# Starting the mixture of experts with the fifth expert, on rows that two thirds of the tokens have filled

## The chip, the cores and the metric

The kernel runs on one core of a Trainium2 chip. The metric is the device time in microseconds (us), the median of several runs. The core has TensorE (PE in the profile, its weight loads PEld), VectorE (DVE), ScalarE (ACT), GpSimd (POOL) and SyncE (SP). SP, ACT and POOL also issue DMAs: the trace calls their queues q1 (SP), q10 (ACT) and q0 (POOL).

## What is computed

Three layers in a row over N = 4 x 576 = 2304 tokens of 512 values, in float32:

```python
scores = scale * q @ k.T, masked to the last 64 positions; attn = softmax(scores); x = attn @ v
do_compute = x @ w_skip > 0                      # the other tokens pass unchanged
e_idx = argmax(x @ w_gate, axis=1)               # one of E = 8 experts for each token
gate_w = softmax(x @ w_gate)[e_idx]
y = gate_w * (relu(x @ w1[e]) @ w2[e])           # w1: 8 x 512 x 1024, w2: 8 x 1024 x 512
x[do_compute] += y
h = x @ w_in;  out = (h * clip(h + 3, 0, 6) / 6) @ w_out      # 512 -> 2048 -> 512
```

One expert's w1 is 2 MiB (2.1 MB), and its w2 too. With the inputs of the timed runs, the counts of routed tokens for experts 0 to 7 are 62, 83, 153, 108, 291, 101, 35 and 59. Of the fifth expert's 291 tokens (expert number 4), 198 are among the first 1536 tokens.

## The kernel before

**Attention and routing.** 18 token tiles of 128 tokens run through attention. VectorE decides the routing in groups of three tiles (`choose`, `assign`, `count`, `place`), and the last group in `count_and_place`. Each finished tile is written by an indirect DMA of POOL (`scatter(T)`) to `x_rows` in DRAM. Every expert has a region of R rows there, from R0 + e * R on. Tokens of the first NTS = 12 tiles that skip the experts go to rows that are packed at the front, and those of the last MT = 6 tiles keep rows of their own.

**The expert stage.** It works on tiles of ET = 64 rows, so the eight experts need 1, 2, 3, 2, 5, 2, 1 and 1 tiles, 17 in all. The tile counts are known only at run time: VectorE writes running sums of them to `tbl`, and each engine reads them with `first_bounds` and loops (`Fori`) inside an unrolled loop over the experts (`expert_tiles`). SP loads the rows of a tile into the single buffer `xin` (`load_rows`, two DMAs of 65 KB); PE transposes them (L929), ACT copies them to `xeT`, PE multiplies by w1 (L960, 128 matmuls), ACT applies relu to four pieces (L1216), PE multiplies by w2 (L972, 32 matmuls), DVE adds (L1656), and POOL scatters the result (L722). In its code PE transposes tile g+1 between L960 and L972 of tile g. The load of tile g+2 waits for that transpose (`s_xet`) and for DVE's copy `xmid` of tile g+1. So a load has about the length of one tile to land.

**Weights.** w1 and w2 have three buffers each, used in turn (e % 3). SP issues w1(0), w2(0) and w1(1) at the end of attention, POOL issues w1(2), and ACT all the others in its own instruction stream, behind the relus of the expert whose buffers they take:

```python
if e + 2 < NE:
    sc.wait_ge(s_y, end)            # expert e is done
    load_w2(sc, e + 2, ...)
if e + 3 < NE:
    load_w1(sc, e + 3, ...)
```

**Before the first tile.** SP loads the first rows only when all 18 scatters have landed (`s_scat`) and the first two paddings too (`s_pad0`; a padding writes 64 neutral rows behind an expert's last token). PE meanwhile runs `idle_turns`, matmuls of 8 on a constant tile, and waits.

**The last layer** starts with transposes of `x_rows` (L988) when the expert stage is over. SP issues its first weights (`load_w_in(0)`, `load_w_out(0)`, `load_w_in(1)`, `load_w_out(1)`, 512 KB each) when its loop comes to the experts with places 4, 5, 6 and 7 in the sequence.

Of the kernel before, what the change touches and what calls it, by code (L numbers as in the profile page):

```python
# [5 lines left out]
def attention_moe_mlp_kernel(nc, q, k, v, moe_w_skip, moe_w_gate, moe_w1, moe_w2,  # L6
# [17 lines left out]
    N = B * S  # L24
    NE, _, F = moe_w1.shape
    F2 = moe2_w_in.shape[1]
    P = 128
# [17 lines left out]
    ET = W  # L45
    R = N + ET
    R0 = N + ET
# [13 lines left out]
    with ctx:  # L61
        def sb(name, shape, dt=fp32):
            return ctx.enter_context(nc.sbuf_tensor(name, shape, dt))

        def sem(name):
            return ctx.enter_context(nc.semaphore(name))
# [124 lines left out]
        early = sb("early", [P, NE])  # L191
        needed = sb("needed", [P, 1], i32)

        bank = [ctx.enter_context(nc.psum_tensor(f"bank{i}", [P, 512], fp32)) for i in range(6)]
# [42 lines left out]
        s_place = sem("s_place")  # L237
        s_scat = sem("s_scat")
        s_cnt = sem("s_cnt")
        s_first = sem("s_first")  # L240
# [3 lines left out]
        s_pad0 = sem("s_pad0")  # L244
        s_pad = sem("s_pad")
        s_padp = sem("s_padp")
# [44 lines left out]

        XT0, XM0, YC0, HC0, YS0 = 1, 1, 1, 4, 16

# [16 lines left out]
        def load_w1(eng, e, signal):  # L310
            eng.dma_start(w1s[e % 3][:, :, :], moe_w1[e].rearrange("(c p) f -> p c f", p=P)).then_inc(signal, 16)

        def load_w2(eng, e, signal):
            eng.dma_start(w2s[e % 3][:, :, :], moe_w2[e].rearrange("(c p) f -> p c f", p=P)).then_inc(signal, 16)

# [140 lines left out]
        def pad_rows(eng, experts):  # L456

            eng.wait_ge(s_const, 1)
            eng.wait_ge(s_cnt, 1)
            return [(e, eng.value_load(cnti[0:1, e:e + 1], min_val=0, max_val=N)) for e in experts]  # L460

# [38 lines left out]
        def _(sp):  # L500
# [25 lines left out]
            load_w2(sp, 0, s_wp2[0])  # L526
            load_w1(sp, 1, s_wp1[1])

# [14 lines left out]
            def load_w_out(it):  # L543
# [3 lines left out]
                sp.dma_start(wor[it % 2][:, :, :], halves[:, :, it % FP, :]).then_inc(s_wor[it % 2], 16)  # L547

            sp.wait_ge(s_tbl, 1)
            for e, first, end in expert_tiles(sp, first_bounds(sp)):  # L550
                if e == 0:

                    sp.wait_ge(s_scat, 16 * NT)
                    sp.wait_ge(s_pad0, 16 * 2)
                elif e == 2:
                    sp.wait_ge(s_pad, 16 * 2)
                elif e == 4:
                    sp.wait_ge(s_padp, 16 * (NE - 5))
                    sp.wait_ge(s_yst, YS0)
                    load_w_in(0)  # L560
                elif e == 5:
                    load_w_out(0)
                elif e == 6:
                    load_w_in(1)
                elif e == 7:
                    load_w_out(1)
                with sp.Fori(0, end - first) as t:
                    g = first + t
                    row = t * ET + (R0 + e * R)
# [48 lines left out]
        def _(pool):  # L618
# [45 lines left out]
            def scatter(T):  # L664
                pool.wait_ge(s_pos, T // GT + 1)
                pool.indirect_dma_start(out=x_rows, out_offset=bass.IndirectOffsetOnAxis(ap=pos[:, T:T + 1], axis=0),
                                        in_=xall[:, T, :, :].rearrange("p h c -> p (h c)"), in_offset=None,
                                        bounds_check=R0 + NE * R - 1, oob_is_err=False).then_inc(s_scat, 16)

# [38 lines left out]

            pads = pad_rows(pool, range(4, NE))
            pool.wait_ge(s_tbl, 1)  # L710

            bounds = first_bounds(pool)
            pool.wait_ge(s_scat, 16 * NT)
            padding(pool, pads[-1:], s_yst)
            padding(pool, pads[:-1], s_padp)
            pool.wait_ge(s_xin, 64)
            load_w1(pool, 2, s_wsoft)
            for e, first, end in expert_tiles(pool, bounds):
                with pool.Fori(0, end - first) as t:
                    pool.wait_ge(s_yc, first + t + 1 + YC0)  # L720
# [20 lines left out]
        def _(pe):  # L741
# [349 lines left out]
        def _(sc):  # L1091
# [116 lines left out]
            take_xe()  # L1208
            padding(sc, pads[2:], s_pad)
            load_w2(sc, 1, s_wp2[1])  # L1210
            for e, first, end in expert_tiles(sc, bounds):
# [16 lines left out]
                if e + 2 < NE:  # L1228
                    sc.wait_ge(s_y, end)
                    fixed(sc)  # L1230
                    if e == 0:
                        sc.wait_ge(s_scat, 16 * NT)
                    load_w2(sc, e + 2, s_wp2[(e + 2) % 3])
# [164 lines left out]
        def _(dve):  # L1398
# [138 lines left out]
            for T in range(NT - 1):  # L1537
# [22 lines left out]
                if T % GT == 2 and T >= 2 * GT + 2:  # L1560
# [32 lines left out]
            then(dve.tensor_tensor(cnts[:, :], cb[:, GS, :], base0[:, :], ALU.subtract))  # L1593
            then(dve.tensor_tensor_scan(routed[:, :], one8[:, :], cnts[:, 0:NE], 0.0, ALU.mult, ALU.add))
# [3 lines left out]
            then(dve.tensor_scalar(shift[:, :], routed[:, :], 2.0, 0.0, ALU.mult, ALU.add))  # L1598
            then(dve.scalar_tensor_tensor(out=early[:, :], in0=first_row[:, 0:NE], scalar=float(MT * P), in1=ntl1[:, :],
                                          op0=ALU.is_lt, op1=ALU.mult))  # L1600
            then(dve.tensor_reduce(first_row[:, NE:NC], early[:, :], axis=AX.X, op=ALU.add))
            dve.tensor_copy(needed[:, :], first_row[:, NE:NC]).then_inc(s_first, 1)
# [35 lines left out]
            for e, first, end in expert_tiles(dve, bounds):  # L1638
                with dve.Fori(0, end - first) as t:
# [10 lines left out]
                    dve.tensor_copy(yo[:, DH:HW], xres[:, DH:HW])  # L1650
                    dve.scalar_tensor_tensor(out=yrow[:, :], in0=xres[:, FLAG:FLAG + 1], scalar=shift[:, e:e + 1],
                                             in1=xres[:, ROW:ROW + 1], op0=ALU.mult, op1=ALU.add)
# [180 lines left out]
```

## Time and profile before

| | |
|---|---|
| median of 3 runs | 672.84 us (672.44 to 673.65) |
| profiled execution, its time | 670.56 us |
| span in its trace | 668.6 us |
| PE busy | 636.6 us, 95% of the span |
| first expert matmul / last layer's first transpose | 132.25 us / 274.00 us |

The span runs from the first to the last instruction, and the profiled time is 1.96 us longer. Times of rows are microseconds from the span's start. A row of a timeline gives start, length, engine, line, operation and tiles, and in brackets how long the engine had been idle and what ended that.

### The profile page before, as it was taken

The page shows a single profiled execution, that of the slowest core. Times are in us where ns is not written, and L with a number is a line of the kernel's source. Part 1 is how long each engine was busy: PE and PEld are TensorE (multiplying, and loading weights), DVE is VectorE, ACT ScalarE, POOL GpSimd, SP SyncE. Part 2 cuts the span into 40 slices and gives each one's busy share as a digit, 9 for nine tenths or more (in the row PEclk, how much of TensorE's full clock was granted, in tenths as well). Part 3 has the DMA queues.
Part 4 walks back from the last instruction along what each step waited for, and adds up shares of the span by engine and source line. Part 5 has one row for each costly group of instructions (what it writes and reads, how often), then busy time and mean ns, then how long its engine had stood idle before and what let it go on. Part 6 is the DMA issues. An engine that isn't in the chain of part 4 may idle for free.

```text
span 668.6 us, 17218 instructions
## 1 busy us (share of the span) xinstructions
PE 636.6 (95%) x6494; PEld 554.9 (83%) x6494; DVE 395.3 (59%) x1063; ACT 321.3 (48%) x674; POOL 88.7 (13%) x152
## 2 busy tenths in 40 slices
PE   7899986689999999999999999999999999999998
PEld 6788874577777888898899998889888988888896
DVE  3677875301111112597776678777777788777743
ACT  4799884011111123564545456654445575444433
POOL 4333542411111111200000002100000021000000
PEclk8999998899999999999999999999999999999999
DMA  9877849599598159722222222622222233222102
GB/s 165 182 163 170 198 133 394 188 337 336 182 309 285 63 182 337 228 67 80 79 80 64 64 63 59 211 79 80 80 63 64 64 110 111 64 63 64 33 0 95
DMA packets 113154, 93.41 MB, mean 140 GB/s; under 512 B 61820, under 2 KB 88960, under 8 KB 113088
## 3 DMA queue, kind: packets, MB, share of 16 engines
q1 hardware_dynamic: 96656, 54.00, 29.5%
q10 hardware_dynamic: 12496, 26.11, 11.4%
q0 software_dynamic: 3936, 12.43, 5.0%
q8 instruction: 41, 0.67, 0.4%
q14 instruction: 25, 0.20, 0.1%
HBM read 80.08 MB, written 12.84 MB: 139 GB/s over the span
## 4 chain that ended last, share of the span: by engine, by line
PE 87%; DMA 5%; DVE 3%; issue 2%; ACT 1%; ACTq 1%; another core or an unknown queue 1%; SPq 0%; DVEq 0%
PE bank L1059 30%; PE av L1001 27%; PE bank L960 9%; PE av L972 8%; DMA xin<-x_rows 4%; PE av L815 3%; PE bank L771 2%; PE bank L831 2%; PE bank L756 2%; DVE sm L1424 1%; PE av L929 1%; PE bank L861 1%; PE av L988 1%; PE bank L846 1%; DMA kraw<-in_k 1%
## 5 line engine op out<-in xcount | busy, mean ns | idle before, releaser
L1059 PE MATMUL bank<-o_hi,g_lo 128*128 128x512 f32 x288 | 114.1, 396 | 0.0
L1059 PE MATMUL bank<-o_hi,g_hi 128*128 128x512 f32 x288 | 113.9, 395 | 0.0
L1059 PE MATMUL bank<-o_lo,g_hi 128*128 128x512 f32 x288 | 113.5, 394 | 0.0
L1001 PE MATMUL av<-xc_hi,w_hi 128*128 128x384 f32 x344 | 89.5, 341 | 0.0
L1001 PE MATMUL av<-xc_hi,w_lo 128*128 128x384 f32 x344 | 88.3, 337 | 0.0
L1001 PE MATMUL av<-xc_lo,w_hi 128*128 128x384 f32 x344 | 88.2, 337 | 0.0
L1720 DVE TENSOR_TENSOR g_lo<-act,g_hi 128x384 fp32r<-128x384 f32 x96 | 53.3, 556 | 43.6 <-ACT g_hi L1292 40.4
L960 PEld LDWEIGHTS bank<-xeT,w1s 128*64 128x64 f32 x2176 | 69.8, 140 | 9.2 <-issue 6.9
L960 PE MATMUL bank<-xeT,w1s 128*64 128x64 f32 x2176 | 71.7, 225 | 4.8 <-issue 3.7
L1292 ACT CAST g_hi<-act 128x384 fp32r<-128x384 f32 x96 | 49.4, 515 | 51.4 <-DVE act L1713 49.4
L1001 PEld LDWEIGHTS av<-xc_hi,w_hi 128*128 128x128 f32 x344 | 63.0, 188 | 13.2 <-DVE act L1713 0.9
L1216 ACT ACTIVATE hT<-bank 128x128 f32<-128x128 f32 x68 | 18.8, 277 | 108.7 <-PE bank L960 101.9
L1282 ACT ACTIVATE rel<-hq,half 128x384 f32<-128x384 f32 x60 | 37.0, 617 | 70.4 <-DVE hq L1706 70.4
L1059 PEld LDWEIGHTS bank<-o_hi,g_lo 128*128 128x128 f32 x288 | 54.0, 188 | 13.0
L1001 PEld LDWEIGHTS av<-xc_lo,w_hi 128*128 128x128 f32 x344 | 62.6, 188 | 0.1
L972 PE MATMUL av<-w2s,hT 128*64 128x256 f32 x544 | 62.5, 382 | 0.0
L1001 PEld LDWEIGHTS av<-xc_hi,w_lo 128*128 128x128 f32 x344 | 62.4, 188 | 0.0
L1059 PEld LDWEIGHTS bank<-o_lo,g_hi 128*128 128x128 f32 x288 | 54.3, 188 | 6.5
L1059 PEld LDWEIGHTS bank<-o_hi,g_hi 128*128 128x128 f32 x288 | 54.0, 188 | 6.2
L972 PEld LDWEIGHTS av<-w2s,hT 128*64 128x64 f32 x544 | 38.0, 137 | 19.6 <-issue 2.7
L1104 ACT ACTIVATE pr<-sm,mx 128x128 f32<-128x128 f32 x144 | 45.7, 396 | 2.3 <-DVE mx L1424 2.1
L1713 DVE SCALAR_TENSOR_TENSOR act<-rel,hq 128x384 f32<-128x384 f32 x60 | 33.5, 558 | 16.7 <-ACT rel L1282 15.1
(177 smaller groups left out, 919.5 us busy)
## 6 DMA issues: line engine op xcount, KB each, us to landing
w2s<-in_moe_w ACTq DMA_DIRECT2D x7, 2048.0 KB
wor<-in_moe_w_out SPq DMA_DIRECT2D x24, 512.0 KB, 3.7
w1s<-in_moe_w ACTq DMA_DIRECT2D x5, 2048.0 KB, 16.8
wir<-in_moe_w_in SPq DMA_DIRECT2D x24, 256.0 KB
wir<-in_moe_w_in SPq DMA_DIRECT2D x48, 128.0 KB
qraw<-in_q SPq DMA_DIRECT2D x36, 128.0 KB
vnow<-in_v SPq DMA_DIRECT2D x36, 128.0 KB
kraw<-in_k SPq DMA_DIRECT2D x34, 128.0 KB
```

Of the source, the lines that this page charges most:

```text
L756: last = pe.transpose(dst[:, pi * P:(pi + 1) * P], src[:, 2 * pi:2 * pi + 2, :].rearrange("p h d -> p (h d)"), ident[:, :])
L815: last = pe.matmul(av[x * W:(x + 1) * W, h // HP, at0:at0 + VW], prT[T % 2][:, h, x * W:(x + 1) * W], (vnow if x else vprev)[:, T % 3, h, ...
L960: last = pe.matmul(bank[m % 4][x * W:(x + 1) * W, (f % 2) * ET:(f % 2 + 1) * ET], w1s[e % 3][:, c, cols:cols + W], xeT[:, c % 2, c // 2, : ...
L972: last = pe.matmul(bank[6][x * ET:(x + 1) * ET, 0:DH], hT[:, f, :], w2s[e % 3][:, f, x * DH:(x + 1) * DH], start=(f == 0), stop=(f == FC - 1))
L1001: last = pe.matmul(into[:, 0:GN], a[it % 2][:, W_AT[w], c, :], b[:, X_AT[x], c, :], start=(n == 0 and fresh), stop=(n == 3 * XQ * len(pair ...
L1059: last = pe.matmul(bank[tile][:, :], a[c][:, i * P:(i + 1) * P], b[it % 2][:, units(it)[c], :], start=(p == 0 and c in (0, 2) and n == 0), ...
L1104: last = sc.activation(pr[T % 2][:, h, :], sm[:, h, :], ACT.Exp, scale=-1.0, bias=mx[T % 2][:, h:h + 1])
L1216: sc.activation(hT[:, 2 * m:2 * m + 2, :], bank[m % 4][:, 0:2 * ET].rearrange("p (f s) -> p f s", f=2), ACT.Relu).then_inc(s_hc, 1)
L1282: sc.activation(rel[n % 2][:, :], quarter(it, c), ACT.Relu, scale=1.0 / 6.0, bias=half[:, :]).then_inc(s_rel, 1)
L1292: sc.copy(g_hi[c][:, :], act[n % 2][:, :]).then_inc(s_ghi, 1)
L1713: dve.scalar_tensor_tensor(out=act[n % 2][:, :], in0=rel[n % 2][:, :], scalar=1.0, in1=quarter(it, c), op0=ALU.min, op1=ALU.mult).then_inc ...
L1720: dve.tensor_tensor(g_lo[c][:, :], act[n % 2][:, :], g_hi[c][:, :].bitcast(fp32), ALU.subtract).then_inc(s_glo, 1)
```

## The change

The sequence of experts becomes 4, 5, 6, 7, 0, 1, 2, 3 (`SEQ`); places 0 to 7 of that sequence take over the roles that the numbers 0 to 7 had for buffers, semaphores and waits. The tile counts by place are then 5, 2, 1, 1, 1, 2, 3 and 2. DVE works out after the twelfth tile how many tiles of the first expert are already full (`whole`), and SP loads these when the first twelve scatters have landed (`s_scat4`); for the rest of that expert's tiles it waits until POOL has seen the last six scatters and the paddings (`s_ready`). POOL takes over ACT's paddings, and issues those of places 2 to 7 between the first and the second expert. w1(1) moves from SP to ACT. PE runs fewer `idle_turns` and transposes the first tile before it reads the table.

```diff
+        SEQ = [(n + NE // 2) % NE for n in range(NE)]
         def load_w1(eng, e, signal):
-            eng.dma_start(w1s[e % 3][:, :, :], moe_w1[e].rearrange(...)).then_inc(signal, 16)
+            eng.dma_start(w1s[e % 3][:, :, :], moe_w1[SEQ[e]].rearrange(...)).then_inc(signal, 16)
@@ SP
             load_w2(sp, 0, s_wp2[0])
-            load_w1(sp, 1, s_wp1[1])
+            sp.sem_inc(s_ready, RD0)
+            sp.wait_ge(s_whole, 1)
+            later = sp.value_load(whole[0:1, 0:1], min_val=RD0 + 1 - TMAX, max_val=RD0 + 1)
+            sp.wait_ge(s_scat4, 16 * NTS)
+            sp.wait_ge(s_ready, later)
+            fixed(sp)
+            load_rows(slice(R0 + SEQ[0] * R, R0 + SEQ[0] * R + ET))
             sp.wait_ge(s_tbl, 1)
             for e, first, end in expert_tiles(sp, first_bounds(sp)):
+                base = R0 + SEQ[e] * R
                 if e == 0:
-                    sp.wait_ge(s_scat, 16 * NT)
-                    sp.wait_ge(s_pad0, 16 * 2)
-                elif e == 2:
-                    sp.wait_ge(s_pad, 16 * 2)
+                    with sp.Fori(0, end - 1) as t:
+                        sp.wait_ge(s_ready, t + later + 1)
+                        fixed(sp)
+                        sp.wait_ge(s_xet, t + 1 + XT0)
+                        sp.wait_ge(s_xmid, t + 1 + XM0)
+                        load_rows(bass.ds(t * ET + (base + ET), ET))
+                    continue
+                if e == 2:
+                    sp.wait_ge(s_padp, 16 * (NE - 2))
@@ POOL
-            pads = pad_rows(pool, range(4, NE))
+            pads = pad_rows(pool, range(2))
+            padding(pool, pads, s_pad0)
+            padding(pool, [(pads[0][0], pads[0][1] + ET)], s_yst)
             pool.wait_ge(s_tbl, 1)
             bounds = first_bounds(pool)
-            pool.wait_ge(s_scat, 16 * NT)
-            padding(pool, pads[-1:], s_yst)
-            padding(pool, pads[:-1], s_padp)
-            pool.wait_ge(s_xin, 64)
+            pool.wait_ge(s_scat, 16 * (NT - NTS))
+            pool.wait_ge(s_pad0, 16 * 2)
+            pool.wait_ge(s_yst, YS0)
+            pool.sem_inc(s_ready, RD0)
             load_w1(pool, 2, s_wsoft)
             for e, first, end in expert_tiles(pool, bounds):
+                if e == 1:
+                    padding(pool, pad_rows(pool, range(2, NE)), s_padp)
@@ PE
-            idle_turns(3)
+            idle_turns(2)
+            pe.wait_ge(s_rkc, NG)
+            pe.wait_ge(s_xin, 32)
+            transpose_x()
+            idle_turns(1)
             pe.wait_ge(s_tbl, 1)
             bounds = first_bounds(pe)
-            idle_turns(2)
-            pe.wait_ge(s_scat, 16 * NT)
-            idle_turns(2)
-            pe.wait_ge(s_xin, 32)
-            transpose_x()
@@ ACT
-            pads = pad_rows(sc, range(4))
-            padding(sc, pads[:2], s_pad0)
-            sc.wait_ge(s_tbl, 1)
-            bounds = first_bounds(sc)
             sc.wait_ge(s_xet, 1 + XT0)
             take_xe()
-            padding(sc, pads[2:], s_pad)
+            sc.wait_ge(s_tbl, 1)
+            bounds = first_bounds(sc)
+            load_w1(sc, 1, s_wp1[1])
             load_w2(sc, 1, s_wp2[1])
@@ DVE, after place(NG - 3)
+            then(dve.tensor_tensor(cnts[:, :], cb[:, GS, :], base0[:, :], ALU.subtract))
+            then(dve.tensor_scalar(full[:, :], cnts[:, SEQ[0]:SEQ[0] + 1], (1 - ET) / 2, -1.0 / ET, ALU.add, ALU.mult))
+            then(dve.tensor_scalar(full[:, :], full[:, :], ROUND, ROUND - (RD0 + 1), ALU.add, ALU.subtract))
+            dve.tensor_copy(whole[:, :], full[:, :]).then_inc(s_whole, 1)
@@ DVE, the table
-            then(dve.tensor_scalar_max(ntl1[:, :], ntl[:, :], 1.0))
+            then(dve.tensor_scalar_max(ntl1[:, 0:1], ntl[:, NE // 2:NE // 2 + 1], 2.0))
+            then(dve.tensor_scalar_max(ntl1[:, 1:NE // 2], ntl[:, NE // 2 + 1:NE], 1.0))
+            then(dve.tensor_scalar_max(ntl1[:, NE // 2:NE], ntl[:, 0:NE // 2], 1.0))
```

Further down, `cnts` is no longer worked out behind the table, and the one operation for `early` becomes two.

## Rows read from the trace of the kernel before

**Rows 1.** The page's busy tenths of PE in 40 slices
```profile
PE   7899986689999999999999999999999999999998
```

**Rows 2.** Chain that ended last: start, length, what
```profile
124.03 3.20 DMA x_rows<-zrow
128.46 2.75 DMA xin<-x_rows
132.25 5.30 PE bank L960 x128
...
206.15 7.09 DMA xin<-x_rows
```

**Rows 3.** Timeline of PE between attention and experts
```profile
118.84 4.33 PE L936 MATMUL bank<-warm 128*128 128x256 f32 x24
123.68 2.15 PE L936 MATMUL bank<-warm 128*128 128x256 f32 x16 [0.52 <-issue]
```

**Rows 4.** Timeline of POOL, scatters and paddings
```profile
110.98 0.97 POOL L666 DMA_INDIRECT x_rows<-xall,pos  x1 [0.30 <-issue]
...
123.20 0.97 POOL L666 DMA_INDIRECT x_rows<-xall,pos  x1 [0.31 <-issue]
127.65 2.33 POOL L465 DMA_DIRECT2D x_rows<-zrow  x4 [3.48 <-DMA x_rows<-xall,pos]
```

**Rows 5.** Timeline of DVE around the table
```profile
108.68 0.20 DVE L1443 TENSOR_REDUCE lg<-bank 128x9 f32<-128x36 f32 x1 [1.05 <-PE bank L874]
...
120.88 0.17 DVE L1592 CAST tbl<-ends 128x8 int32<-128x8 f32 x1
...
122.44 0.15 DVE L1602 CAST needed<-first_row 128x1 int32<-128x1 f32 x1
131.24 0.29 DVE L1637 COPY xmid<-xin 128x260 f32<-128x260 f32 x1 [8.65 <-DMA xin<-x_rows]
```

**Rows 6.** Timeline of PE, a tile without weight traffic, and the stage's end
```profile
221.30 0.44 PE L929 MATMUL av<-ident,xin 128*128 128x128 f32 x2
...
225.18 4.29 PE L960 MATMUL bank<-xeT,w1s 128*64 128x64 f32 x128
229.40 0.44 PE L929 MATMUL av<-ident,xin 128*128 128x128 f32 x2
...
274.00 1.20 PE L988 MATMUL bank<-ident,xn 128*128 128x128 f32 x9
```

**Rows 7.** Stretch 132:134: busy us of PE, PEld, DVE, ACT, POOL; PEclk, DMA share, GB/s
```profile
132.00:134.00 2.00, 1.75 (x32) 1.76 (x34) 0.00 (x0) 0.11 (x1) 0.00 (x0) 0.50 0.37 98
```

**Rows 8.** Timeline of ACT's queue, first weight load after each expert
```profile
141.66 0.38 ACTq L314 DMA_DIRECT2D w2s<-in_moe_w  x1
...
160.03 0.39 ACTq L314 DMA_DIRECT2D w2s<-in_moe_w  x1
...
184.52 0.38 ACTq L314 DMA_DIRECT2D w2s<-in_moe_w  x1
...
241.60 0.39 ACTq L314 DMA_DIRECT2D w2s<-in_moe_w  x1
```

**Rows 9.** DMA queue of ACT from 160 to 175, then from 175 to 183: packets, MB, share
```profile
q10 hardware_dynamic: 1604, 4.33, 79.5%
...
q10 hardware_dynamic: 9, 0.02, 0.7%
```

**Rows 10.** Timeline of SP's queue, first and third of its three weight loads
```profile
95.72 0.62 SPq L311 DMA_DIRECT2D w1s<-in_moe_w  x1
...
96.94 5.51 SPq L311 DMA_DIRECT2D w1s<-in_moe_w  x1
```

**Rows 11.** DMA queues of SP and POOL, from 96.94 to 102.45, then 97 to 119.5
```profile
q1 hardware_dynamic: 591, 1.50, 89.6%
...
q1 hardware_dynamic: 2272, 6.33, 76.8%
q0 software_dynamic: 593, 2.01, 22.2%
```

More of the change, by code:

```diff
@@ L45, in attention_moe_mlp_kernel @@
     ET = W
-    R = N + ET
+    R = N + 2 * ET
     R0 = N + ET
@@ L192, in attention_moe_mlp_kernel @@
         needed = sb("needed", [P, 1], i32)
+        full = sb("full", [P, 1])
+        whole = sb("whole", [P, 1], i32)
         bank = [ctx.enter_context(nc.psum_tensor(f"bank{i}", [P, 512], fp32)) for i in range(6)]
@@ L238, in attention_moe_mlp_kernel @@
         s_scat = sem("s_scat")
+        s_scat4 = sem("s_scat4")
+        s_whole = sem("s_whole")
+        s_ready = sem("s_ready")
         s_cnt = sem("s_cnt")
@@ L244, in attention_moe_mlp_kernel @@
         s_pad0 = sem("s_pad0")
-        s_pad = sem("s_pad")
         s_padp = sem("s_padp")
@@ L288, in attention_moe_mlp_kernel @@
         s_last = sem("s_last")
-        XT0, XM0, YC0, HC0, YS0 = 1, 1, 1, 4, 16
+        XT0, XM0, YC0, HC0, YS0, RD0 = 1, 1, 1, 4, 16, 64
+        SEQ = [(n + NE // 2) % NE for n in range(NE)]
         SCALE = float(D) ** -0.5
@@ L310, in load_w1 @@
         def load_w1(eng, e, signal):
-            eng.dma_start(w1s[e % 3][:, :, :], moe_w1[e].rearrange("(c p) f -> p c f", p=P)).then_inc(signal, 16)
+            eng.dma_start(w1s[e % 3][:, :, :], moe_w1[SEQ[e]].rearrange("(c p) f -> p c f", p=P)).then_inc(signal, 16)
         def load_w2(eng, e, signal):
-            eng.dma_start(w2s[e % 3][:, :, :], moe_w2[e].rearrange("(c p) f -> p c f", p=P)).then_inc(signal, 16)
+            eng.dma_start(w2s[e % 3][:, :, :], moe_w2[SEQ[e]].rearrange("(c p) f -> p c f", p=P)).then_inc(signal, 16)
         def wait_w1(eng, e):
@@ L459, in pad_rows @@
             eng.wait_ge(s_cnt, 1)
-            return [(e, eng.value_load(cnti[0:1, e:e + 1], min_val=0, max_val=N)) for e in experts]
+            return [(SEQ[e], eng.value_load(cnti[0:1, SEQ[e]:SEQ[e] + 1], min_val=0, max_val=N)) for e in experts]
         def padding(eng, rows, signal):
@@ L568, in _ @@
                     g = first + t
-                    row = t * ET + (R0 + e * R)
+                    row = t * ET + base
                     sp.wait_ge(s_xet, g + XT0)
@@ L1231, in _ @@
                     if e == 0:
-                        sc.wait_ge(s_scat, 16 * NT)
+                        sc.wait_ge(s_scat, 16 * (NT - NTS))
                     load_w2(sc, e + 2, s_wp2[(e + 2) % 3])
@@ L1598, in _ @@
             then(dve.tensor_scalar(shift[:, :], routed[:, :], 2.0, 0.0, ALU.mult, ALU.add))
-            then(dve.scalar_tensor_tensor(out=early[:, :], in0=first_row[:, 0:NE], scalar=float(MT * P), in1=ntl1[:, :],
-                                          op0=ALU.is_lt, op1=ALU.mult))
-            then(dve.tensor_reduce(first_row[:, NE:NC], early[:, :], axis=AX.X, op=ALU.add))
+            for a, b in ((slice(0, NE // 2), slice(NE // 2, NE)), (slice(NE // 2, NE), slice(0, NE // 2))):
+                then(dve.scalar_tensor_tensor(out=early[:, a], in0=first_row[:, b], scalar=float(MT * P), in1=ends[:, a],
+                                              op0=ALU.is_lt, op1=ALU.mult))
+            then(dve.tensor_reduce(first_row[:, NE:NC], early[:, :], axis=AX.X, op=ALU.max))
             dve.tensor_copy(needed[:, :], first_row[:, NE:NC]).then_inc(s_first, 1)
@@ L1650, in _ @@
                     dve.tensor_copy(yo[:, DH:HW], xres[:, DH:HW])
-                    dve.scalar_tensor_tensor(out=yrow[:, :], in0=xres[:, FLAG:FLAG + 1], scalar=shift[:, e:e + 1],
+                    dve.scalar_tensor_tensor(out=yrow[:, :], in0=xres[:, FLAG:FLAG + 1], scalar=shift[:, SEQ[e]:SEQ[e] + 1],
                                              in1=xres[:, ROW:ROW + 1], op0=ALU.mult, op1=ALU.add)
```

5 lines of the change are left out of this document (1 added, 4 removed).

## The prediction

> **What bounds the kernel now.** I read the page's busy tenths first. PE is at nine tenths in nearly every slice [rows 1], and the dips below eight are all in the first third: attention, and the passage from attention to the experts. So a change helps only if it takes idle time out of PE's row or work off it. Then the chain that ended last. Between the last attention work and the first expert matmul at 132.25 it consists of DMAs: a padding that ends at 127.2 and the load of the first rows that ends at 131.2 [rows 2]. PE has nothing to do there but its constant matmuls [rows 3]. From 132.25 to 274.00 PE works off 17 tiles, 141.75 us. A tile without weight traffic takes 229.40 - 221.30 = 8.10 us, 4.3 of it L960, some 3.65 L972 [rows 6]. 17 of these are 137.7, so 4.05 us of that stage are losses. Behind 274.00 nothing depends on the order of the experts, so the end moves with the end of the expert stage.
>
> **What the early start gives.** The twelfth scatter is issued at 110.98. The last one was issued at 123.20 and POOL was let go at 127.65, so by 4.4 us later it has landed [rows 4]; that puts the twelfth at 115.4. SP's load takes the 3.5 us from 127.7 to 131.2 [rows 2, 5], so the rows are there at about 118.9. With w1(1) gone from SP's queue the weight traffic that runs beside it until 119.5 ends some 5 us earlier [rows 11], which helps. PE's two idle turns are 16 of the 24 matmuls that ended at 123.17; a warm one takes 2.15 / 16 = 0.134, so the 16 end at 123.17 - 8 x 0.134 = 122.1 [rows 3]. The rows wait for PE, with 3 us in hand. Then transposes 0.4 (122.5), one idle turn 1.1 (123.6), the table's reading 0.5 as in the gap before the second row [rows 3], and 0.2 for the loop: first L960 at 124.3. The table is three operations of 0.2 instead of one, so ready at 121.5 instead of 121.05 [rows 5]: 2 us before PE reads it. The four added operations for `whole` (0.8 us) stand in VectorE's idle 1.05 us before 108.68 [rows 5]; without that cover the last scatters would come 0.8 later, which the early tiles no longer wait for. **Gain so far 132.25 - 124.3 = 7.95 us.**
>
> **The first tiles.** 198 tokens are there after twelve tiles, three full tiles of 64. The fourth needs the last scatter (127.6) and three paddings, issued from 124.2 on at 0.58 each [rows 4] and landed some 3 us later, so about 129; its load is due at about 139. No wait. But the load of the second tile needs VectorE's `xmid`: VectorE ends its routing at 122.6 [rows 5], 0.4 later in the new code, reads the table (0.5) and copies (0.3): 123.8. By then ACT has issued w1(1) and w2(1). A load of rows took 7.1 us beside weights and 2.75 on a free queue [rows 2]. I take 6.5, near the loaded one because the weights have only just started: 130.3. PE, now warm, is through L960 at 124.3 + 4.3 = 128.6 and stands for 1.7 us. After 2.1 us of idling PE ran at 0.50 of its clock [rows 7] and L960 took 5.30 instead of 4.3 [rows 2, 6]; for this shorter stop I take half of that 1.0, 0.5 (bounds 0 and 1.0). The first tile is 8.1 + 2.2 = 10.3. The other losses of before are 4.05 - 1.0 for its cold first tile; 2.0 of these 3.05 stay, since three queues meet in one place instead of in two (bounds 1 and 4: the six paddings that POOL moves behind the first expert, 3.5 us of issuing, lie before its next scatter but add 0.8 MB to a loaded stretch). The stage without any shortage of weights is then 137.7 + 2.2 + 2.0 = 141.9, nearly the old one.
>
> **What the new order costs.** This is where I expect the result to be decided. ACT issues a pair of loads (4.2 MB) at the end of each expert. Before, the issues lie 18.4 and 24.5 us apart, and after that seven tiles bring three pairs in 57 us [rows 8]. Now three one-tile experts (places 2, 3, 4) stand in a row, and four pairs are issued at the ends of places 1, 2, 3 and 4, one tile apart. How long is a pair? The one issued at 160.03 was through before 175, and the next 8 us moved 0.02 MB [rows 9]: about 14.6. The long stretch of 8.34 MB in 22.5 us gives 0.371 MB/us [rows 11]. Tiles take 0.27 MB per 8.1 us of that, 0.033, so a load of 2.1 MB behind others takes 2.1 / 0.338 = 6.2 us, and a first one 2.2 us more. A pair is 12.4 us against 8.1 of a tile.
>
> Times in the new kernel: place 0 ends at 124.3 + 10.3 + 4 x 8.15 = 167.2, place 1 at 183.6. From there ACT's queue delivers w2(3) by 192.0, w1(4) by 199.6 (with 1.4 for `load_w_out(0)` between), w2(4) by 205.8, w1(5) by 213.4 (with 1.4 for `load_w_in(1)`), w2(5) by 219.6. PE at its own pace wants w2(4) at 204.6, w1(5) at 208.1 and w2(5) at 212.8. By transport alone it waits 1.2, then 4.1, then 1.5: **6.8 us.**
>
> There is a second cost. ACT issues in its own stream, so a DMA instruction that is not accepted holds the relus behind it, and L972 waits for them. SP's first and third weight loads show it: 0.62 us for the first and 5.51 for the third [rows 10], let in when SP's queue had moved 1.5 MB [rows 11], some 0.7 of the first load. In ACT's stream there were never three loads open, and its issues took 0.4 [rows 8]. I take the same rule for ACT's queue (bounds: nothing, and until the first load is wholly through). Place 2 ends at 191.8: w1(5) is third behind w1(4) and w2(4) and enters at 192.0 + 0.7 x 7.6 = 197.3; L972 starts at 197.6 instead of 196.6, **1.0**. Place 3 ends at 200.9: w2(5) enters at 203.9, w1(6) when 0.7 of w1(5) is through, 211.1; L972 of place 4 starts at 211.4 and ends at 215.1 instead of 209.1, **6.0**. Then w2(6) waits for 0.7 of w2(5), w1(7) for 0.7 of w1(6), 223.9; L972 of place 5 starts at 224.2 and ends at 227.9 instead of 223.3, **4.6**. These 11.6 us contain the waits for transport. Two stops of over 4 us each leave PE at the lower clock afterwards: 1.0 each by the 5.30 against 4.3, so 2.0 (bounds 0 and 3). Total **13.6**. The later places have two and three tiles and catch up.
>
> **Sum.** Start -7.95, stage without shortage 141.9 - 141.75 = +0.15, shortage +13.6: +5.8 us. The profiled execution took 670.56, so its counterpart would take 676.4. The median of the runs shown is 672.84, and on that scale I predict **678.6 us**.
>
> **The rivals.** *Transport alone.* ACT's queue takes a third load at once. For it: ACT's own issues were accepted in 0.4 [rows 8]. Against: SP's 5.51 us for the same size. Price 6.8 plus 1.0 for the clock: -7.95 + 0.15 + 7.8 = 0.0, so 672.8, within its own 669.5 to 676. *No shortage (the other side).* The weights come as fast as the one-tile experts want them. For it: the small drop between tiles of before. Its point of decision: five loads must be in by 212.8, from 185.8 on, with 2.8 us for the last layer's, so at most 4.8 us each. Against: 6.2 by the rows. Then only start and stage remain, -7.8: 665.0. *Held longer.* If a queue lets the third load in only when the first is through, each of the three holds grows by some 2 us, or the rows' loads add more beside them: 684. *The start isn't early.* If the twelfth scatter lands over 3 us later than I say, as under the heavy traffic of that stretch it could, the first tile slips by the excess, up to 3 us; that widens each case and is in the range.
>
> The Trainium skill, page "DMA: Bandwidth & Descriptors", section "Specifications", puts the fabric's ceiling at 435 GB/s. An estimate from that page: 2.1 MB in 4.8 us, which just meets the point of decision, so by that rule the time would be that of the no-shortage rival. The trace does not agree here: 371 MB per millisecond over 22.5 us at queues that never ran dry [rows 11].
>
> **How the numbers follow.** The forecast 0.58, transport alone 0.17, no shortage 0.13, held longer 0.12. 0.2% is 1.3 us, about what a measurement of this kernel can tell from no change. Faster: no shortage 0.13, the lower part of transport alone 0.05 and of the forecast (a short hold, a small clock loss) 0.04: 0.22. The same: 0.08 of transport alone, 0.08 of the forecast: 0.16. Slower: 0.62. The range 669.5 to 684 leaves out no shortage and the tail of held longer, some 0.18; the forecast's own range is 674 to 682.
>
> **What would show it.** The first L960 near 124.3, and the first expert over near 167. ACT's DMA issues at the ends of places 2, 3 and 4 lasting about 5, 10 and 9 us in all instead of some 1. PE idle before L972 of places 4 and 5, released by ACT's relus, and about 0.5 of the clock behind each. The first L988 near 280. If the holds are absent and PE waits at L960 of place 5 instead, transport alone is right; if L988 stands near 266, my load time is wrong. A first L960 later than 126 would make the early start wrong.

## The result, and the profile after

| | before | changed |
|---|---|---|
| median, us | 673.25 (672.44 to 674.8, 4 runs) | 687.72 (686.2 to 688.32, 4 runs) |
| profiled execution, us | 670.56 | 686.2 |
| last matmul of the ranks to first expert matmul, us | 13.55 | 6.88 |
| expert stage (first L960, now L980, to first L988, now L1008), us | 141.75 | 162.01 |
| last layer behind it, us | 394.6 | 394.6 |

The changed kernel is slower by 2.1% (ratio 1.0209, 95% interval 1.0182 to 1.0235). The forecast was 678.6 in a range of 669.5 to 684: the direction is right, the size is 9 us short. Everything below that is read from a trace rests on one profiled execution of each kernel. Lines have moved: L960 is now L980, L972 is L992, L929 is L950, L988 is L1008, L1216 (ACT's relus) is L1233, L311 and L314 are L318 and L321.

First the page's busy tenths of PE, as in [rows 1]. A slice is 17.1 us. The 6 at 120 to 137 us has become an 8, which is the earlier start. The 5 at 171 to 188 and the two 7 at 205 to 240 are new, and lie in the expert stage.

```profile
PE   7899986899597799999999999999999999999998
```

The start, from the timeline of all engines, against [rows 2, 3, 5]. Columns: start, length, engine and line, operation, and in brackets the idle time before it and what ended it.

```profile
121.10 0.21 PE L814 MATMUL av<-oh,before 128*128 128x36 bf16 x1 [1.89 <-DVE oh L1481]
...
121.23 3.76 PE L957 MATMUL bank<-warm 128*128 128x256 f32 x16
...
124.79 0.63 PE L950 MATMUL av<-ident,xin 128*128 128x128 f32 x2
...
127.47 0.37 ACT L1196 COPY xeT<-av 128x256 f32<-128x256 f32 x1 [7.34 <-remote]
127.89 0.30 DVE L1660 COPY xmid<-xin 128x260 f32<-128x260 f32 x1 [2.39 <-issue]
...
127.98 3.95 PE L980 MATMUL bank<-xeT,w1s 128*64 128x64 f32 x128 [0.86 <-ACT xeT L1196]
...
128.43 5.90 SPq L538 DMA_DIRECT2D xin<-x_rows  x4
130.26 0.38 ACTq L318 DMA_DIRECT2D w1s<-in_moe_w  x1
```

The rows of the first tile wait for PE, as they should. PE's 16 idle matmuls took 3.76 us, 0.235 each, where I had priced the last of them warm, 0.134. ScalarE copies the transposed rows only at 127.47, and PE waits 0.86 for it. The transposes had ended at 125.42; the row puts ScalarE's wait down to "remote", and what held it for 2.05 us the trace doesn't show. This comes back below, in the kernels where the copy was not late. From VectorE's last routing operation (it ended at 125.5) to its first `xmid` lie 2.39 us that the timeline doesn't fill. The chain that ended last names them (start, length, what):

```profile
125.50 0.48 DVEq L449
126.01 0.24 DVEq L449
126.36 0.31 DVEq L449
126.99 0.58 DVEq L449
```

L449 is the reading of the table into a register. Before, engines did this long before their first rows came, so it cost nothing that could be seen.

Now the stage. The length of each tile, from one L980 to the next (first to seventeenth):

```
before   9.1 10.3  8.1  8.2  8.3  8.0   8.2  8.1   8.2   8.5   8.0  8.1  8.0  8.2  8.1  7.7  8.7
changed  8.4  9.0  7.7  8.0  8.0  8.1  19.0  8.1  13.3   9.4  14.2  8.1  8.1  8.1  8.0  8.1  8.2
```

The lengths are worked out from the starts. I number the tiles from 0, so the long ones are tiles 6, 8 and 10. In the sequence of experts, place 0 has tiles 0 to 4, place 1 has 5 and 6, places 2, 3 and 4 have one tile each (7, 8, 9), place 5 has 10 and 11. Tile 6 lies between L980 and the rows of tile 7, the first of place 2. The timeline of PE:

```profile
177.37 4.21 PE L980 MATMUL bank<-xeT,w1s 128*64 128x64 f32 x128
189.73 0.69 PE L950 MATMUL av<-ident,xin 128*128 128x128 f32 x2 [8.15 <-DMA xin<-x_rows]
190.35 6.21 PE L992 MATMUL av<-w2s,hT 128*64 128x256 f32 x32
...
212.59 5.34 PE L992 MATMUL av<-w2s,hT 128*64 128x256 f32 x32 [3.02 <-ACT hT L1233]
...
223.67 3.67 PE L992 MATMUL av<-w2s,hT 128*64 128x256 f32 x32 [0.31 <-ACT hT L1233]
...
232.06 2.12 PE L980 MATMUL bank<-xeT,w1s 128*64 128x64 f32 x49 [2.40 <-issue]
...
235.97 5.59 PE L992 MATMUL av<-w2s,hT 128*64 128x256 f32 x32 [1.17 <-ACT hT L1233]
```

PE waited 8.15 us for rows, then ran L992 in 6.21 instead of 3.67. Who kept the rows? The waits of SP's queue over 168 to 190 us have one entry (us in total, times, longest):

```profile
SPq L585 <- DMA x_rows<-zrow: 18.6, 1, 18.6
```

L585 is the loop right behind `sp.wait_ge(s_padp, ...)` of place 2, and what ended the wait is the paddings (`x_rows<-zrow`): SyncE stands for 18.6 us until the paddings of places 2 to 7 have landed. GpSimd's timeline says when they were issued:

```profile
170.94 0.97 POOL L743 DMA_INDIRECT x_rows<-yo,yrow  x1 [6.95 <-DVE yo L1679]
175.83 3.53 POOL L472 DMA_DIRECT2D x_rows<-zrow  x6 [3.92 <-issue]
```

They come behind place 0's last scatter and behind 3.92 us in which GpSimd reads the six counts. They are on the way from 178.83 for 7.70 us, since the weights of places 2 and 3 are on the way too; SP's load follows at 186.92, and the rows arrive at 189.7. The chain that ended last runs through all of this.

Tiles 8 to 10 are the stop that I had forecast. ScalarE's queue, against [rows 8]:

```profile
205.21 6.31 ACTq L318 DMA_DIRECT2D w1s<-in_moe_w  x1
...
218.47 4.13 ACTq L318 DMA_DIRECT2D w1s<-in_moe_w  x1
...
227.88 7.01 ACTq L318 DMA_DIRECT2D w1s<-in_moe_w  x1
```

Before, each of these took 0.4 to 1.0. While ScalarE stands in the issue, its relus wait, and PE's L992 waits for the relus. The stretches (busy us of PE, PEld, DVE, ACT, POOL; granted clock, DMA share, GB/s):

```profile
188.00:196.00 8.00, 6.27 (x32) 3.53 (x34) 0.50 (x3) 0.37 (x1) 0.00 (x0) 0.53 0.35 99
...
204.00:219.00 15.00, 11.58 (x214) 8.75 (x212) 2.06 (x8) 1.05 (x5) 0.98 (x1) 0.89 1.04 378
219.00:234.00 15.00, 11.46 (x254) 9.62 (x250) 3.07 (x9) 2.08 (x7) 2.22 (x2) 0.97 1.04 388
```

Around the stop of tile 6 the granted clock was 0.53, close to the lower of PE's two levels. And from 204 to 234 the DMA engines are full: their share is 1.04, and they move 378 to 388 GB/s.

**Where the 15.99 us went** (L1008 at 289.99, L988 at 274.00). Attention ended 2.40 later (121.10 against 118.70); the two traces are apart from the start of attention on, which the change leaves alone. Over the traces of this study the third group of 32 score matmuls starts between 17.6 and 21.3 us and the last rank matmul between 116.97 and 122.33, so this is spread of one execution, not the change. Start: 6.88 - 13.55 = -6.67. Tile 6: 19.02 - 8.10 = +10.92. Tiles 8 to 10: 36.88 - 24.3 = +12.58. The other 13 tiles and all else: -3.24. Sum 15.99. Without the spread it is 13.6, near the 14.5 of the medians.

### The profile page after: what moved, and what is told of

It is laid out like the page before. It is cut to its first block, busy times and chain, and to the rows that moved or that the text cites. A ratio compares the mean times of both kernels' runs of the same rounds, so it can differ in the third digit from the quotient of the medians.

```text
span 684.6 us, 17158 instructions
## 1 busy us (share of the span) xinstructions
PE 643.0 (94%) x6462; PEld 556.6 (81%) x6462; DVE 395.9 (58%) x1069; ACT 320.0 (47%) x674; POOL 91.8 (13%) x157
## 4 chain that ended last, share of the span: by engine, by line
PE 83%; DVE 4%; DMA 4%; ACTq 3%; issue 2%; ACT 2%; another core or an unknown queue 1%; POOLq 1%; SPq 0%; DVEq 0%; POOL 0%
PE bank L1079 29%; PE av L1021 27%; PE av L992 9%; PE bank L980 6%; ACTq L318 3%; PE av L836 2%; PE bank L792 2%; PE bank L852 2%; DMA xin<-x_rows 2%; PE bank L777 2%; DVE sm L1441 1%; DMA x_rows<-zrow 1%; ACT pr L1124 1%; PE bank L882 1%; PE bank L867 1%
## 5 line engine op out<-in xcount | busy, mean ns | idle before, releaser
L980 PEld LDWEIGHTS bank<-xeT,w1s 128*64 128x64 f32 x2176 | 68.9, 138 | 10.0 <-issue 7.4
L980 PE MATMUL bank<-xeT,w1s 128*64 128x64 f32 x2176 | 71.1, 223 | 5.4 <-issue 3.6
L1233 ACT ACTIVATE hT<-bank 128x128 f32<-128x128 f32 x68 | 17.6, 279 | 121.5 <-PE bank L980 93.8
L992 PE MATMUL av<-w2s,hT 128*64 128x256 f32 x544 | 68.6, 409 | 4.5 <-ACT hT L1233 4.5
L992 PEld LDWEIGHTS av<-w2s,hT 128*64 128x64 f32 x544 | 40.3, 147 | 28.5 <-issue 8.0
```

The source lines that it names most:

```text
L980: last = pe.matmul(bank[m % 4][x * W:(x + 1) * W, (f % 2) * ET:(f % 2 + 1) * ET], w1s[e % 3][:, c, cols:cols + W], xeT[:, c % 2, c // 2, : ...
L992: last = pe.matmul(bank[6][x * ET:(x + 1) * ET, 0:DH], hT[:, f, :], w2s[e % 3][:, f, x * DH:(x + 1) * DH], start=(f == 0), stop=(f == FC - 1))
L1233: sc.activation(hT[:, 2 * m:2 * m + 2, :], bank[m % 4][:, 0:2 * ET].rearrange("p (f s) -> p f s", f=2), ACT.Relu).then_inc(s_hc, 1)
```

## The experiments

Twelve kernels ran. The theory after the result: three causes, (1) SyncE's wait for paddings issued late, (2) ScalarE held in the issue of a third load, (3) behind (2), too few bytes per microsecond for three one-tile experts in a row. Rivals: the stop of tile 6 is transport; (2) alone is the cause of tiles 8 to 10.

### Paddings ahead of the first expert

```
             padding(pool, pads, s_pad0)
+            padding(pool, pad_rows(pool, range(2, NE)), s_padp)
...
-                if e == 1:
-                    padding(pool, pad_rows(pool, range(2, NE)), s_padp)
```

> The changed kernel, but POOL issues the paddings of places 2 to 7 ahead of the table instead of between the first and the second expert. Theory: the 8.15 us for which PE waits for rows at 181.6 is SP's wait for these paddings, and with PE's low clock behind it the tile lost 10.9 us; the kernel falls from 687.7 to about 677. Rival: the rows are late because their load lies in queues full of weights and paddings; then the loss stays where the weights are, and the kernel stays at 684 or more.

680.77 us, ratio 1.0091 (1.0058 to 1.0125). Tile 6 took 8.15 us: cause (1) holds. A new stop came at tile 2, which took 14.4, so less was won than the 10.9 of tile 6, and the time stayed above the 677 of the theory. PE's timeline there, and then GpSimd's:

```profile
151.56 5.73 PE L991 MATMUL av<-w2s,hT 128*64 128x256 f32 x32 [3.90 <-DVE yo L1678]
```

```profile
131.23 2.93 POOL L472 DMA_DIRECT2D x_rows<-zrow  x5 [0.39 <-issue]
136.68 0.80 POOL L318 DMA_DIRECT2D w1s<-in_moe_w  x1 [2.53 <-issue]
137.79 1.04 POOL L742 DMA_INDIRECT x_rows<-yo,yrow  x1 [0.30 <-issue]
```

The scatter of the first tile, issued at 137.79 behind six paddings and w1(2) in the same queue, had landed only when VectorE's write to `yo` began, at 150.63: VectorE had stood 11.38 us for it, and PE stood behind VectorE.

### Two experts interleaved

The sequence is 4, 0, 5, 1, 6, 2, 7, 3 instead of 4, 5, 6, 7, 0, 1, 2, 3, so that no three one-tile experts stand in a row; the second kernel has the paddings early as well.

```
-        SEQ = [(n + NE // 2) % NE for n in range(NE)]
+        SEQ = [n // 2 if n % 2 else NE // 2 + n // 2 for n in range(NE)]
```

> The changed kernel with the sequence 4, 0, 5, 1, 6, 2, 7, 3 (5, 1, 2, 2, 1, 3, 1 and 2 tiles), so that no two one-tile experts follow each other, and the paddings where the change puts them. Theory: ACT's holds and the waits for weights (12.5 us over three tiles) shrink to some 2, but the second expert has one tile only, so SP comes to the wait for the paddings one tile sooner and PE stands 16 us instead of 8; together about 685. Rival, the wait at 181.6 is traffic: it shrinks with the weights, and the kernel comes to 676 or less.

> Both: sequence 4, 0, 5, 1, 6, 2, 7, 3 and the paddings ahead of the table. Theory: what is left is the early start, 4 us or more, less some 2 us of holds: 669 to 672, at or below the kernel before. Rival: an early start under full queues gains nothing; 674 to 677.

The first: 688.68, ratio 1.0234 (1.0187 to 1.0281); tile 5, the one before place 2 now that place 1 has a single tile, took 25.31 with a wait of 15.22 for rows, and only one hold was left (2.89). So the wait is tied to place 2, and it costs the more the sooner place 2 comes. The second: 672.62, ratio 0.997 (0.9941 to 0.9999). All tiles were at 7.7 to 8.2 us but for 9.25 (tile 6), 11.55 (tile 11) and the first, 14.65. That one's stop is an order of two issues, as the timeline of all engines shows:

```profile
128.97 0.38 ACTq L318 DMA_DIRECT2D w1s<-in_moe_w  x1
129.12 0.30 DVE L1659 COPY xmid<-xin 128x260 f32<-128x260 f32 x1 [2.38 <-issue]
...
129.66 2.39 SPq L538 DMA_DIRECT2D xin<-x_rows  x2
...
137.47 0.30 DVE L1670 COPY xmid<-xin 128x260 f32<-128x260 f32 x1 [7.62 <-DMA xin<-x_rows]
```

ScalarE asked for w1(1) 0.7 us before SyncE asked for 65 KB of rows, and these took 7.8 us; in the changed kernel the rows went 1.8 us ahead and were there after 4.2. They were ahead there only because ScalarE's copy of the first transposed rows was 2.05 us late: in this kernel the copy followed the transposes at once.

### The order alone, in the kernel before

> The kernel before with nothing but the new sequence 4, 5, 6, 7, 0, 1, 2, 3: no early start, w1(1) on SP, paddings where they were. Theory: the three one-tile experts in a row cost 12 to 13 us whatever the start does: 685 to 687, with ACT's third weight load lasting 4 to 7 us three times. Rival: the holds come from the changed start (w1(1) on ACT's queue, weights later by a load); then 673 to 676.

683.04, ratio 1.0118 (1.0085 to 1.0152). First L960 at 132.23 as before, stage 154.33, 12.58 longer. Tiles 8 and 10 took 14.63 and 15.79, the others 8.0 to 9.4, and only two loads were held where the theory had three:

```profile
199.56 6.77 ACTq L313 DMA_DIRECT2D w1s<-in_moe_w  x1
...
207.39 6.27 PE L974 MATMUL av<-w2s,hT 128*64 128x256 f32 x32 [3.19 <-ACT hT L1218]
...
222.58 8.54 ACTq L313 DMA_DIRECT2D w1s<-in_moe_w  x1
...
232.18 5.83 PE L974 MATMUL av<-w2s,hT 128*64 128x256 f32 x32 [4.85 <-ACT hT L1218]
```

This is the shortage without anything else of the change: 12.6 us in the trace. Tiles 8 to 10 lost 14.7, and the other tiles lost 2.1 less than before. The medians, 683.04 against 674.57 of the kernel before measured beside it, give 8.5, and the theory's 685 to 687 was not reached; the traced execution of the kernel before (670.56) was faster than that median. Either number is more than the 6.67 of the early start.

### Half of w2, by two shapes

```
-            eng.dma_start(w2s[e % 3][:, :, :], ...)
+            n = DM // 2 if e >= 3 else DM
+            eng.dma_start(w2s[e % 3][:, :, 0:n], ...[:, :, 0:n])
```

and in the other kernel `[:, 0:n, :]` with half of the rows; both start from the kernel with the order alone. Both leave out half of w2 for places 3 to 7, so their results are not those of the program, and only their times are of use.

> The kernel before with only the new sequence, as e4_order_only, but of w2 for places 3 to 7 only the left half of every row is loaded (1024 pieces of 1 KB instead of 2 KB); the right half keeps the weights of an earlier expert. Half the bytes, as many pieces. Theory, the queue is full by its number of pieces: ACT's third load is still held, for a shorter time, 2 to 5 us in two or three places, and the kernel stays 3 us or more above the one before. Rival, the cost is the transport of 12 us of bytes for each pair: with a quarter of them gone there is no shortage and no hold over 1.5 us; the same time as e6_w2_half_rows.

> The same, but of w2 for places 3 to 7 the first half of the rows is loaded in full width (512 pieces of 2 KB); the other rows keep the weights of an earlier expert. Half the bytes and half the pieces. Theory: w1, w2 and w1 open together are now as many pieces as two full loads, which were always accepted at once, so no hold over 1.5 us at the end of place 2, and the whole kernel is 2 us or more faster than e5_w2_half_width. Rival: no difference between the two.

673.78, ratio 1.001 (0.9971 to 1.0048), and 674.92, ratio 1.0019 (0.9986 to 1.0053). The stage took 145.32 and 145.02: with a quarter fewer weight bytes from place 3 on, 9.0 and 9.3 of the 12.58 are gone. Half of the width leaves as many pieces of half the size, half of the rows leaves half as many. The third load was held 2.02 us in the first (against 6.77) and not at all in the second:

```profile
199.30 2.02 ACTq L313 DMA_DIRECT2D w1s<-in_moe_w  x1
```

```profile
198.42 0.55 ACTq L313 DMA_DIRECT2D w1s<-in_moe_w  x1
```

The bytes are the same and move equally fast (374 and 372 GB/s from 199 to 205 us), so in these two traces the hold depends on the number of pieces, not only on bytes. The two times can't be told apart, so the hold of 2.02 cost nothing measurable, and the 2 us between them that the theory expected aren't there. What is left is a tile 9 of 12.55 and 12.14 us; most of it is a gap of 2.2 to 2.8 us within L960 that is put down to the issue, as in the changed kernel at 232.06. What PE waits for there isn't settled. One thing stands beside the gaps: a packet of queue q8, which the profile calls "instruction", moves where the gap begins, between 229.4 and 229.6 in the changed kernel (gap from 229.66 to 232.06) and between 211.4 and 211.6 with half of the width (gap from 211.3 to 214.1). That PE waits for its instructions there is a guess that no run tests.

### Rows first, and paddings by need

The first kernel is the interleaved one with early paddings, where ScalarE reads the table only after VectorE's first `xmid`. The second has this too, but issues four paddings early and four after place 0, with SyncE's wait at place 4.

```
             take_xe()
+            sc.wait_ge(s_xmid, 1 + XM0)
             sc.wait_ge(s_tbl, 1)
```

```
-                if e == 2:
-                    sp.wait_ge(s_padp, 16 * (NE - 2))
-                elif e == 4:
+                if e == 4:
+                    sp.wait_ge(s_padp, 16 * (NE - 4))
...
-            pads = pad_rows(pool, range(2))
+            pads = pad_rows(pool, range(4))
```

> As e3_interleaved_pads_early, but ACT waits for the xmid copy of the first tile before it reads the table and issues w1(1) and w2(1), so that the rows of the second tile enter the queues first. Theory: the 5.2 us for which PE waited for the second tile's rows there, and its low clock behind, were the order of these two issues; the first tile falls from 14.65 to 8.5 us. About 667, unless POOL's queue (six paddings and w1(2) ahead of the first scatter) then stops the third tile as in e1_pads_early: 671. Rival: the rows are as late behind any traffic; 672.

> As e7_rows_first, but only the paddings of places 0 to 3 are issued ahead of the table, those of places 4 to 7 between the first and the second expert, where SP waits for them at place 4. Theory: both stops are gone, that of the third tile and that of SP; 665 to 669, below e7_rows_first. Rival: SP's wait at place 4 still holds rows, or the third tile still stops; at or above e7_rows_first.

671.28, ratio 0.9987 (0.9952 to 1.0023): the first tile fell from 14.65 to 9.3, and the stop on `yo` came at tile 2 (14.03). A mended stop uncovered the next. The second, 668.83, ratio 0.994 (0.9899 to 0.9981), is 0.6% faster than the kernel before, with an interval that stays below 1. Its tiles 0, 1 and 6 took 9.43, 11.85 and 10.34.

### Paddings by need in the changed kernel's own order, and w1 by GpSimd

```
             elif e >= 5:
+                eng.wait_ge(s_wlate[e - 5], 16)
...
+                if 2 <= e < NE - 3:
+                    load_w1(pool, e + 3, s_wlate[e - 2])
...
-                if e + 3 < NE:
+                if e < 2:
                     load_w1(sc, e + 3, s_wp1[e % 3])
```

> The changed kernel in its own order of experts, with one thing moved: the paddings of places 0 to 3 are issued before the first expert and those of places 4 to 7 between the first and the second, and SyncE waits for the latter at place 4, not at place 2. Theory (the stop of tile 6 is SyncE's wait at place 2 for paddings that GpSimd issues only after the first expert): tile 6 falls from 19.0 to some 8.1 us, nothing new appears at tile 2 (only four paddings stand ahead of the first rows, and no w1 more than before), the three holds of ScalarE (4 to 7 us each) stay, and the time falls by some 11 us to 677, ratio about 1.005. Rival (tile 6 starves of transport, whoever waits): it keeps some 5 us or more of its stop, 682 or above. Rival (the paddings ahead of w1(2) hold the first expert's scatters, as with all eight early): tile 2 at 12 to 14 us, about 681.

> The kernel of the paddings by need in the changed order, and besides w1 of places 5, 6 and 7 is issued by GpSimd after the last scatter of places 2, 3 and 4, not by ScalarE behind w2. The bytes are the same and fall due at the same tiles; what goes is ScalarE's third load in a row. Theory (the stops of tiles 8 to 10 are ScalarE held in its own issue while the relus and the copies of the next rows wait): ScalarE's weight issues fall to 0.4 to 1 us each, tiles 8 and 10 to 8 to 9 us, and the time falls by 8 to 12 us against the kernel of the paddings by need, to about 667. Rival (transport: the bytes are late, the hold only shows it): TensorE waits for w1 or w2 of places 5 and 6 themselves, and the time stays within 3 us of the other kernel's. Rival (a load of 2 MB in GpSimd's queue stands before the scatters of the next expert, as six paddings did): the write buffer yo stops tiles two later by 3 to 4 us each, the time is between the two.

> The best kernel so far (experts 4, 0, 5, 1, 6, 2, 7, 3, rows of the first tile ahead of w1(1), paddings by need) with w1 of places 5, 6 and 7 issued by GpSimd after the last scatter of places 2, 3 and 4. Theory (holds of 5.1 and 2.8 us on ScalarE cost 1 to 3 us of tiles): the two go, 3 us less, about 666, ratio 0.990. Rival (here the holds lay beside TensorE's work, and the 2 MB before GpSimd's scatters now cost instead): no gain, 669 to 673.

Paddings by need alone: 681.94, ratio 1.0115 (1.0066 to 1.0163). Tile 6 fell to 8.96, but the first tile rose to 17.12: here again w1(1) went at 128.10, 0.7 us before the rows at 128.83, which the expectation had not foreseen. Nothing in the edit moved w1(1). ScalarE's copy simply was not late:

```profile
125.81 0.37 ACT L1195 COPY xeT<-av 128x256 f32<-128x256 f32 x1 [5.37 <-PE av L949]
```

The same copy stood at 127.47 in the changed kernel, 2.05 us behind its transposes. So the changed kernel's quick first tile was luck, and its order of the two issues isn't secured by the code. Tiles 8 to 10 took 35.34, 11.0 over three of 8.1. (The edit by which w1 goes to GpSimd is the one shown; both kernels have the paddings by need.)

With w1 taken off ScalarE's queue: 687.69, ratio 1.0206 (1.0157 to 1.0255), 5.7 us slower by the medians. None of ScalarE's weight issues took longer than 0.66 us, and tile 10 fell to 8.15. But tiles 8 and 9 took 14.42 and 19.88. PE:

```profile
211.97 6.54 PE L984 MATMUL bank<-xeT,w1s 128*64 128x64 f32 x128 [5.45 <-DMA w1s<-in_moe_w]
...
225.92 6.10 PE L996 MATMUL av<-w2s,hT 128*64 128x256 f32 x32 [7.04 <-DMA w2s<-in_moe_w]
```

Now PE waits for the weights themselves, and for those of place 4: w1(4), asked for at 190.07, was there at 211.9, and w2(4), asked for at 197.84, at 225.8. The stretches, same columns as above:

```profile
198.00:212.00 14.00, 8.00 (x156) 6.05 (x150) 2.56 (x10) 1.49 (x5) 3.58 (x4) 0.94 1.03 375
212.00:232.00 20.00, 12.96 (x168) 10.14 (x170) 0.29 (x2) 2.52 (x7) 0.00 (x0) 0.61 0.96 349
```

The engines were nearly as full as before (375, 349), but w1(5), w2(5) and w1(6), asked for from 201.65 to 209.71, shared them with w2(4), which was due first. With the hold, in the kernel with the paddings by need, PE began to use w2(4) at 221.65, 19.2 us after its issue at 202.45; here it was 28. So taking the hold away doesn't take the loss away: the hold shows a shortage of transport, and the reading that fits both kernels is that by keeping later loads out it protects the earlier ones. That GpSimd's queue itself serves such a load differently isn't separated from this. In the interleaved order, where less is short, the same edit gave 669.68, ratio 0.9942 (0.9906 to 0.9977), against 0.994 without it. The hold of 5.20 at the end of place 1 stayed, since it is w1(4)'s, which ScalarE still issues; the one of 2.83 went, and nothing came of it, as the expectation's rival had it.

### Both stops mended, in the changed kernel's order

> The changed kernel in its own order of experts with the paddings by need, and ScalarE reads the table only after VectorE's first xmid, so that the rows of the second tile are asked for ahead of w1(1). What is left of the change's losses should be the shortage of weights at places 3 to 5 alone. Theory: the first tile is 8.5 to 9.5 us where it was 17.1 in the kernel with the paddings by need, tile 6 stays at some 9, tiles 8, 9 and 10 together stay some 11 us over their 24, ScalarE's holds stay at 4 to 7 us, and the span is 680.7 - 7.6 = 673, ratio about 1.001. Rival (a stop that is mended returns at the next unguarded place, as the third tile's did in the interleaved order): tile 2 at 14 us, 678 to 680. Rival (the weights, asked for 1 us later, come later through the whole row of one-tile places): tiles 8 to 10 lose 2 us more.

677.28, ratio 1.0077 (1.0046 to 1.0108). Against paddings by need alone, the first tile fell from 17.12 to 13.65, not to 9: the rows, asked for at 126.31 and 2.4 us ahead of w1(1), still took 6.9 us. Tile 6 took 9.61, tiles 8 to 10 36.26, 12.0 over. The 673 of the theory was missed by these rows. Why the rows were that slow here and 4 us in the interleaved kernel, with the same issues around them, is open.

## Why the prediction was right and wrong

**The step that failed** is "the six paddings that POOL moves behind the first expert ... lie before its next scatter". I asked what is queued behind them on GpSimd and not who waits for them: SyncE's own wait at place 2, in the diff, comes one two-tile expert later. Forecast at nothing (but 0.8 MB more), measured at 10.92 us. The parts were to be had: place 0 over at 167.2 by my own times, six issues of 0.58, a read of six counts, and a landing beside a pair of weight loads, against SyncE's load of tile 7's rows, which is due as soon as tile 6's are transposed. That the wait makes the 10.9 is shown by the early paddings (tile 6 at 8.15), by the interleaved order (one tile sooner, 15.22 of waiting), and most plainly by the paddings by need: four paddings still go behind place 0, but SyncE waits for them only at place 4, and tile 6 took 8.96.

**The shortage** was forecast at 13.6 and came to 12.58 in tiles 8 to 10. The order alone had 14.7 in these tiles and 12.58 over its whole stage (8.5 by medians), so that the last two numbers are equal is chance. The holds were forecast as about 5, 10 and 9 us at the ends of places 2, 3 and 4; they were 6.31, 4.13 and 7.01, and so the loss lies in tiles 8 and 10 more than in 9. So the sum was near and its division was not. The rule of acceptance was too early: I let a third load in when 0.7 of the first had moved, but from the issue of w2(4) at 204.81, when w2(3) was through, to the acceptance of w1(5) at 211.52 ScalarE's queue moved 1.87 MB, 0.9 of w1(4). My account of it as a second cost beside transport is wrong in one point: I gave transport alone 6.8 us, and taking the hold away lost 5.7 us more instead of winning some, so the hold was no cost on top that could be saved. The rival of transport alone had assumed that loads come in the order of due times; without the hold, those in flight at once shared the engines and the first was late.

**The start** was forecast at 7.95 and gave 6.67. The idle turns are one part: the first 16 ended 3.89 after the last rank's matmul began, forecast 3.4. The other is what lies between the transposes and the first L980, 3.19 us against 2.2: the turn of 8 took 2.06 instead of 1.1, at the lower clock too, and PE then waited 0.86 for ScalarE's copy. Where that copy followed the transposes at once (paddings by need, the same order of experts), transposes to first L980 took 2.18, as forecast, with the turn of 8 at 1.65 and 0.25 of idling behind it; so some 0.6 of the miss of 1.0 is the late copy, and the rest goes with the turn. The reading of the table, which I had priced at 0.5 by a gap of PE's, took VectorE 2.39; this set when the second tile's rows were asked for, 128.43, and cost tile 0 little only because w1(1) was asked for later still. The first L980 at 127.98 rather than 124.3 is this and the 2.40 of attention.

**The small terms** were too dear. I had put 2.2 us on the first tile and 2.0 on other losses; tiles 0 and 1 together lost 1.3 (by luck, as the first tiles of 14.65 to 17.12 in other kernels show), and all 13 tiles outside the stops with them 0.8. That is 3.4 us to the good, and it hid part of the missed wait.

By terms: -7.95 became -6.67 (+1.3), +0.15 became -3.24 (-3.4), 13.6 became 12.58 (-1.0), nothing became 10.92. Forecast +5.8, found +13.6, besides attention's 2.4. Experiments bear out each large term: the shortage by the order alone, the wait by the early paddings and the paddings by need. But taking the wait away never gave all of its 10.9, since the changed kernel's own order kept a stop at tile 0 or 2 in each of the four kernels tried; the best of them stands at 1.0077, about what I had forecast for the change (678.6 / 672.84 = 1.0086).

**The rule from the Trainium skill** in the prediction was the fabric's ceiling of 435 GB/s (the Trainium skill, "DMA: Bandwidth & Descriptors", "Specifications"). The changed kernel stays below that ceiling with its DMA engines full: 378 and 388 GB/s in two stretches of 15 us with a DMA share of 1.04. The estimate that took the ceiling for the rate of these loads had no shortage, and that is what failed in it.

## What to carry to other kernels

When a step moves later on one engine, list everyone who waits for its semaphore, and set the new issue time plus its flight under load against each due time; the engine that issues it is the last place where the cost will show. An order of work that puts several short stages with full-size loads in a row needs bytes per stage against the rate (here 4.2 MB for each 8.1 us at 0.38 MB/us), and handing loads to another engine didn't mend that here, whereas interleaving long and short stages mended most of it. A small load that the next step needs should be issued ahead of a large one, by a dependence and not by luck: with 0.7 us in the wrong order the first tile took 14.65 to 17.12 us, and 8.1 to 10.1 in the right one, with one exception of 13.65 that isn't explained.

## What the runs showed of the hardware

- An engine's DMA instruction for a third 2 MB load, with two open in its queue, often stands until part of them is through: 2.11 to 8.54 us on ScalarE over these kernels, 4.13 to 7.01 in the changed one, where 0.9 of the first had moved (w1(5)). With as many pieces of half the size in every second load it stood 2.02, with half as many pieces 0.55.
- With three later loads of two engines beside it, w2(4) took 28 us from its issue; where ScalarE's hold kept later loads out, PE used it after 19.2.
- Reading the few values of a table into registers took VectorE some 2.4 us and ScalarE, up to its next DMA issue, 1.9 to 2.4; six counts took GpSimd 3.9.
- Behind waits of 3.0 to 8.2 us for rows, relus or `yo` PE ran the next L992 (by its line in each kernel) in 5.3 to 6.3 us instead of 3.67; the granted clock was 0.53 in the stretch of the changed kernel.
- Six paddings and a 2 MB load ahead of it in GpSimd's queue: a scatter issued at 137.79 had landed by 150.6.
